# State updates moved into the attention block, state products last, and value products added on TensorE

### What is the reference?

```python
def _attn_ref(r, k, v, w, u):            # 2 batches, 8 heads, 768 tokens, 48 channels a head
    for t in range(S):
        cur = einsum('bhd,bhe->bhde', u * k[t], v[t])
        y[t] = einsum('bhd,bhde->bhe', r[t], state + cur)
        state = w * state + einsum('bhd,bhe->bhde', k[t], v[t])

def _moe_ref(x, p, w1, w2):              # x is y, 1536 tokens x 384; 4 experts, 1024 wide
    for e in range(4):
        out += p[:, e:e + 1] * (relu(x @ w1[e]) @ w2[e])      # p: shares normalized over experts

def _moe2_ref(x, w_in, w_out):           # 2048 wide
    return elu(x @ w_in) @ w_out
```

### Which lines change?

`update` leaves its place between the expert's steps. In units 0 to 3 it stands ahead of the value products, and from unit 4 on between them and the score products. Its additions go to the two banks of psW (units 0 to 4) or of psA, none to psY. The products with the carried states follow both halves of the score products, each waiting for its own state, and the next scores wait for all states. On VectorE `states` moves from behind the masks to behind the dots from unit 4 on, and `queries` is made one unit earlier. In units 0 to 5 TensorE adds the two value products in PSUM (two plain products with the identity for each half, in place of one transpose), and GpSimd leaves its addition out. Two of the three fillers `keep_warm` go, units 1 to 3 are copied out in one piece, and the first `move_tail` waits for three units.

```diff
--- before.py
+++ after.py
@@ -55,6 +55,7 @@
 TABLES = 2 + SC.bit_length() - 1
 MOVES = 2 * KT * 16
 EARLY = 6
+ADDED_BY_PE = 6
 WHI_AT = [2, 3, 3, 4, 4, 5, 5, 6]
 WLO_UNIT = [3, 4, 4, 5, 5, 6, 6, 7]
 assert D <= HP and KT * (HP - D) == D and THIRDS * TW == S and LW <= 512 and TW + 2 * D <= 512 and LW + 2 * D <= 512
...
@@ -134,8 +135,7 @@
         ks = sb("ks", [P, 2, 2, D2])
         rk = sb("rk", [P, 2, 2, D2])
         q = sb("q", [P, 2, 2, 2])
-        vv = sb("vv", [P, 2, 2, D2])
-        vq = sb("vq", [P, 2, 2, 2, HP])
+        vv = sb("vv", [P, 2, 2, 2, 2, HP])
         am = sb("am", [P, 2, LW])
         st = sb("st", [DP, GP, PARTS + 1, D])
         dpn = sb("dpn", [P, TOK // P, E])
...
@@ -255,7 +255,7 @@
 
         def heads_of(u):
 
-            split = 0 < u < GP or u % GP == GP - 1
+            split = u % GP == GP - 1
             return [slice(0, D), slice(HP, DP)] if split else [slice(0, DP)]
 
         def x_unit(k, u, rows):
...
@@ -269,7 +269,7 @@
         def added(u, i):
 
             c, odd = divmod(i, 2)
-            bank, at = (psY, TW) if not odd else (psW2[0], 0) if u <= LAG else (psA[0], LW)
+            bank, at = (psW2[odd], 0) if u <= LAG else (psA[odd], LW)
             return bank[:, at + c * D:at + (c + 1) * D]
 
         def x2_tile(k, t):
...
@@ -324,7 +324,7 @@
             def move_tail(t):
 
                 part = HP - D
-                sp.wait_ge(xlo_done, GP * t + (GP - 1 if t else 1))
+                sp.wait_ge(xlo_done, GP * t + GP - 1)
                 for hd in range(2):
                     for g in range(KT):
                         rows = slice(HP * hd + part * g, HP * hd + part * (g + 1))
...
@@ -441,19 +441,18 @@
             def values(v):
                 b = v % 2
                 wait(pool, q_done, v + 1)
+                if v >= 2:
+                    wait(pool, o_mm, 2 * v - 2)
                 for a in range(2):
                     nc.gpsimd.tensor_tensor(
-                        vv[:, a, :, :].rearrange("p c (h d) -> p (c h) d", d=D),
+                        vv[:, b, a, :, :, 0:D].rearrange("p c h d -> p (c h) d"),
                         rows(V_BEFORE if a else V_NOW, home(v)).rearrange("p c (h d) -> p (c h) d", d=D),
                         q[:, a, :, :].rearrange("p c h -> p (c h)").unsqueeze(2).broadcast_to([P, 4, D]),
                         ALU.mult).then_inc(vv_done, 1)
-                wait(pool, vv_done, 2 * v + 2)
-                if v >= 2:
-                    wait(pool, o_mm, 2 * v - 2)
-                nc.gpsimd.tensor_tensor(vq[:, b, :, :, 0:D].rearrange("p c h d -> p (c h) d"),
-                                        vv[:, 0, :, :].rearrange("p c (h d) -> p (c h) d", d=D),
-                                        vv[:, 1, :, :].rearrange("p c (h d) -> p (c h) d", d=D),
-                                        ALU.add).then_inc(vq_done, 1)
+                if v >= ADDED_BY_PE:
+                    wait(pool, vv_done, 2 * v + 2)
+                    now, old = [vv[:, b, a, :, :, 0:D].rearrange("p c h d -> p (c h) d") for a in range(2)]
+                    nc.gpsimd.tensor_tensor(now, now, old, ALU.add).then_inc(vq_done, 1)
 
             for b in range(EARLY):
                 for p in range(0, P, SC):
...
@@ -595,28 +594,40 @@
             queries(0)
             dots(0)
             keys(1)
-            for u in range(KS):
-                if 1 <= u <= NU:
+            queries(1)
+            for u in range(LAG):
+                if u:
+                    evacuate(u - 1)
+                mask(2 * u)
+                mask(2 * u + 1)
+                states(u)
+                if u == 1:
+                    gates()
+                dots(u + 1)
+                keys(u + 2)
+                queries(u + 2)
+            for u in range(LAG, KS):
+                j = 2 * (u - LAG)
+                if u <= NU:
                     evacuate(u - 1)
                 if u < NU:
                     mask(2 * u)
                     mask(2 * u + 1)
-                    states(u)
-                if u + 1 < NU:
-                    queries(u + 1)
                 t, r = divmod(u - LAG - 1, GP)
                 if t >= 0 and r == GP - 1:
                     sums(t)
-                for i in range(2):
-                    j = 2 * (u - LAG) + i
-                    if 0 <= j < JS:
-                        low_step(j)
-                    if i == 0 and u + 1 < NU:
-                        dots(u + 1)
                 if u + 2 < NU:
                     keys(u + 2)
-                if u == 1:
-                    gates()
+                if j < JS:
+                    low_step(j)
+                if u + 2 < NU:
+                    queries(u + 2)
+                if u + 1 < NU:
+                    dots(u + 1)
+                if u < NU:
+                    states(u)
+                if j < JS:
+                    low_step(j + 1)
             dve.wait_ge(w0_free, 2 * TG)
             dve.sem_inc(w_free, KT)
 
...
@@ -810,11 +821,8 @@
             def update(u):
 
                 pe.wait_ge(ks_done, u + 1)
-                if u >= 1:
-                    pe.wait_ge(st_done, states_to(u - 1))
-                    pe.wait_ge(xlo_done, u)
                 if u > LAG:
-                    pe.wait_ge(am_done, 2 * u + 1)
+                    pe.wait_ge(am_done, 2 * u + 2)
                 for c in range(2):
                     for swap in range(2):
                         for i in range(2):
...
@@ -843,12 +851,21 @@
 
             def local(a):
                 u, c, t, g = chunk(a)
-                y = psY[:, c * CH:(c + 1) * CH]
+                y = even_odd(psY[:, c * CH:(c + 1) * CH])
+                v_now, v_old = [vv[:, u % 2, k, c, :, :].rearrange("p h d -> p (h d)") for k in range(2)]
                 if c == 0:
-                    pe.wait_ge(vq_done, u + 1)
-                    pe.wait_ge(st_done, states_to(u))
-                pe.matmul(even_odd(y), vq[:, u % 2, c, :, :].rearrange("p h d -> p (h d)"), ident[:, :],
-                          start=(c == 0), stop=False, is_transpose=True, skip_group_check=True)
+                    if u:
+                        pe.wait_ge(xlo_done, u)
+                    if u < ADDED_BY_PE:
+                        pe.wait_ge(vv_done, 2 * u + 2)
+                    else:
+                        pe.wait_ge(vq_done, u - ADDED_BY_PE + 1)
+                if u < ADDED_BY_PE:
+                    pe.matmul(y, v_now, ident[:, :], start=(c == 0), stop=False, skip_group_check=True)
+                    pe.matmul(y, v_old, ident[:, :], start=False, stop=False, skip_group_check=True)
+                else:
+                    pe.matmul(y, v_now, ident[:, :], start=(c == 0), stop=False, is_transpose=True,
+                              skip_group_check=True)
 
             def output(a):
                 u, c, t, g = chunk(a)
...
@@ -860,22 +877,28 @@
                     b = LV[l]
                     for hd in range(2):
                         rows = slice(HB * hd, HB * (hd + 1))
-                        mm = pe.matmul(second(y[HP * hd:HP * hd + D, :], b),
-                                       vl[home(u)][rows, (l * 2 + c) * D:(l * 2 + c + 1) * D],
-                                       am[rows, a % 2, l * HB:(l + 1) * HB],
-                                       start=False, stop=(l == 0 and part(u, 2 * c) == 0),
-                                       skip_group_check=True)
-                if c == 0:
-                    pe.wait_ge(r0_done, u + 1)
-                for i in range(2):
-                    s = part(u, 2 * c + i)
+                        pe.matmul(second(y[HP * hd:HP * hd + D, :], b),
+                                  vl[home(u)][rows, (l * 2 + c) * D:(l * 2 + c + 1) * D],
+                                  am[rows, a % 2, l * HB:(l + 1) * HB],
+                                  start=False, stop=False, skip_group_check=True)
+
+            def carried(u):
+
+                g = u % GP
+                pe.wait_ge(r0_done, u + 1)
+                for i in range(PARTS):
+                    s, c = part(u, i), i // 2
+                    y = psY[:, c * CH:(c + 1) * CH]
                     if s:
+                        if i:
+                            pe.wait_ge(st_done, states_to(u, i - 1))
                         for hd in range(2):
                             rows = slice(HP * hd, HP * hd + D)
-                            mm = pe.matmul(y[rows, SC * i:SC * (i + 1)], st[rows, g, s % (PARTS + 1), :],
-                                           r0[rows, u % 2, c * CH + SC * i:c * CH + SC * (i + 1)],
+                            mm = pe.matmul(y[rows, SC * (i % 2):SC * (i % 2 + 1)], st[rows, g, s % (PARTS + 1), :],
+                                           r0[rows, u % 2, SC * i:SC * (i + 1)],
                                            start=False, stop=True, skip_group_check=True)
-                mm.then_inc(o_mm, 1)
+                    if i % 2:
+                        mm.then_inc(o_mm, 1)
 
```

(27 more changed lines are left out.)

### What did one profiled run look like?

The page is one execution under the profiler, slowest core; times in us unless marked ns, Lnnn a source line. Parts: engine busy times, 40 slices in busy tenths (PEclk is TensorE's granted clock), DMA queues, the critical chain, the costliest instruction groups (busy, mean ns, idle before and its releaser), DMA issues.

```text
span 711.0 us, 14575 instructions
## 1 busy us (share of the span) xinstructions
PE 699.2 (98%) x5731; PEld 596.4 (84%) x5731; DVE 337.8 (48%) x797; ACT 174.2 (24%) x306; POOL 201.0 (28%) x256
## 2 busy tenths in 40 slices
PE   8899999999999999999999999999999999999998
PEld 5699999999998888888888888888878888788886
DVE  6876676767422233141314142432465455645454
ACT  1231111111133111231111321213342324422232
POOL 8797565545434000350000420003500003400000
PEclk9999999999999999999999999999999999999999
DMA  8836643444154000140000320001400002001011
GB/s 227 233 116 191 204 113 101 129 134 121 38 183 130 0 0 0 44 133 0 0 0 0 88 88 0 0 0 37 140 1 1 0 0 66 22 1 44 1 43 44
DMA packets 26398, 47.53 MB, mean 67 GB/s; under 512 B 4160, under 2 KB 15728, under 8 KB 26224
## 3 DMA queue, kind: packets, MB, share of 16 engines
q1 hardware_dynamic: 26352, 46.89, 22.4%
HBM read 43.31 MB, written 2.38 MB: 64 GB/s over the span
## 4 chain that ended last, share of the span: by engine, by line
PE 95%; DVE 3%; ACT 1%; issue 1%; POOL 0%; DVEq 0%
PE psW L806 11%; PE psW L808 10%; PE psW L807 10%; PE psH L806 8%; PE psH L807 8%; PE psH L808 8%; PE psA L808 6%; PE psA L807 6%; PE psA L806 6%; PE psY L863 4%; PE psY L808 4%; PE psY L806 4%; PE psY L807 4%; PE psA L839 4%; PE psY L875 1%; PE psY L850 1%
## 5 line engine op out<-in xcount | busy, mean ns | idle before, releaser
L407 POOL TENSOR_TENSOR w_lo<-raw,w_hi 128x768 fp32r<-128x768 f32 x48 | 90.2, 1894 | 351.7 <-ACT w_hi L699 351.7
L806 PE MATMUL psW<-h_hi,w_hi 128*128 128x512 f32 (+1 forms) x384 | 138.2, 360 | 1.9 <-DVE h_lo L668 1.9
L808 PE MATMUL psW<-h_hi,w_lo 128*128 128x512 f32 (+1 forms) x384 | 134.1, 349 | 0.0
L807 PE MATMUL psW<-h_lo,w_hi 128*128 128x512 f32 (+1 forms) x384 | 134.0, 349 | 0.0
L806 PE MATMUL psH<-x,w_hi 128*128 (+1 forms) x324 | 111.3, 344 | 0.0
L807 PE MATMUL psH<-x,w_hi 128*128 (+1 forms) x324 | 110.8, 342 | 0.0
L808 PE MATMUL psH<-x,w_lo 128*128 (+1 forms) x324 | 110.7, 342 | 0.0
L806 PEld LDWEIGHTS psW<-h_hi,w_hi 128*128 128x128 f32 x384 | 72.3, 188 | 15.0 <-issue 2.7
L808 PEld LDWEIGHTS psW<-h_hi,w_lo 128*128 128x128 f32 x384 | 72.4, 188 | 9.4
L807 PEld LDWEIGHTS psW<-h_lo,w_hi 128*128 128x128 f32 x384 | 72.4, 188 | 9.2
L628 DVE SCALAR_TENSOR_TENSOR h_lo<-psA,h_hi 128x512 fp32r<-128x512 f32 x36 | 24.9, 692 | 102.1 <-ACT h_hi L721 102.1
(11 more groups left out here) (112 smaller groups left out, 1014.5 us busy)
## 6 DMA issues: line engine op xcount, KB each, us to landing
raw<-in_w_units SPq DMA_DIRECT2D x48, 384.0 KB, 3.1
arena<-in_rows SPq DMA_DIRECT2D x20, 288.0 KB, 2.8
arena<-in_v_l SPq DMA_DIRECT2D x20, 240.0 KB, 3.6
arena<-p_scratch SPq DMA_DIRECT2D x1, 2304.0 KB, 8.6
out<-acc SPq DMA_DIRECT2D x9, 256.0 KB, 2.1
arena<-in_k_t SPq DMA_DIRECT2D x20, 112.0 KB, 2.0
arena<-in_r_t SPq DMA_DIRECT2D x20, 112.0 KB, 2.5
arena<-in_rows SPq DMA_DIRECT2D x40, 48.0 KB, 2.8
```

Source lines behind the costliest of these rows:

```text
L407: nc.gpsimd.tensor_tensor(w_lo[:, f, :], raw[:, f % RAW, :], w_hi[:, f, :].bitcast(F32), ALU.subtract).then_inc(w_done, 1)
L806: pe.matmul(o, a_hi, b_hi, start=start, stop=False, skip_group_check=True)
L807: pe.matmul(o, a_hi, b_lo, start=False, stop=False, skip_group_check=True)
L808: return pe.matmul(o, a_lo, b_hi, start=False, stop=stop, skip_group_check=True)
```

### What were the times without the change?

| | |
|---|---|
| time, median of 3 runs | 712.65 us (711.77 to 713.32) |
| the profiled execution | 712.83 us, span 711.0 us |
| TensorE (PE) busy | 699.2 us, 98% |
| VectorE (DVE) busy | 337.8 us, 48% |
| GpSimd (POOL) busy | 201.0 us, 28% |
| ScalarE (ACT) busy | 174.2 us, 24% |
| PE busy in 18 to 40 us | 19.09 of 22 us |
| PE busy in 60 to 80 us | 19.53 of 20 us |
| PE busy in 100 to 200 us | 100 of 100 us |
| granted TensorE clock, 0 to 18 us, and from 18 us | 0.91, and 1.00 |

### What was predicted before the run?

TensorE bounds the first 200 us: a chain in units 0 to 3, always busy from unit 4. 3.5 + 4 + 0.5 - 0.8 - 6.5 = 0.7 us gained, likeliest put at 2: 710.6 us, 8 in 10 within 704.5 to 716.0.

### What happened to the run time?

Run time stayed within half a per cent, up by 0.34%.

The changed kernel takes 713.94 us (median of 16 runs, 711.95 to 715.72) where the kernel before takes 711.53 us (16 runs, 710.25 to 713.32). The ratio is 1.0034, with a 95% interval of 1.0024 to 1.0044: slower by 2.4 us. The profiled execution has a span of 713.9 us, 2.9 us more than before; both profiled executions are longer than the median of their kernel (715.68 and 712.83 us).

A forecast was written before the change was run, and what follows sets the result against it.

The forecast's parts named there:

- should run ahead: GpSimd in the steady units: without the early additions it would get ahead, though its dots input had ended 2 us into the block.
- the ordinary units: State additions behind low step, queries and dots on VectorE: in these units they come just in time, no cost put.
- The way to the other side: GpSimd stays late, state products wait 0.2 us and more behind dots every unit: 716 us; slower in all 0.25.
- The update beside other narrow products: TensorE, steady units: the update's 16 matmuls cost 0.2 us there; 0.2 us back in each of 20 units, 4 us.
- The start: Units 0 to 3: shorter chain before the output product, so the first expert step, at 36.83 us, comes 3.5 us earlier.
- a wait for states: Unit 4: state additions pushed back on VectorE make TensorE wait 0.9 us, part of 6.5 us in all.
- The two units with four plain products: Units 4 and 5 on TensorE: values by four plain products in place of two transposes cost 0.8 us together.
- The tiles' first units: Four units: VectorE's sums, about 1 us, and a later first step delay the states; some 1.4 us waiting each.

### Why was the prediction wrong?

I had forecast 710.6 us, 2 us less than the 712.65 us known then, with a chance of 0.52 for faster. The kernel took 713.94 us beside 711.53: inside the range (704.5 to 716.0), but 2.4 us slower.

**The main cause.** On VectorE the change put a unit's states behind the dots of the next unit and the keys of the one after, and in the same unit it made TensorE's state products and next scores wait for those states. Dots and keys are fed by a loop in which TensorE has no part: GpSimd's products, its queries for the states, the load of r and k that waits for them, the load of rows that stands behind that load in the queue, and GpSimd again. The loop took 8.04 us a unit before (96.46 us for twelve) and 8.41 us in the changed kernel; TensorE alone needs 7.77 us for a changed unit. Tied to the loop, TensorE took 100.88 us for twelve units while GpSimd's products took 100.87 us. With the states put ahead of the dots alone the kernel took 711.5 us; with them ahead of all work for coming units 709.1 us; and with VectorE's order left alone and only the rows' load put ahead of the r and k load 711.2 us. That the new order's wait for this loop made the kernel slower is shown by these three. The old kernel with nothing but the dots put ahead of its states took 747.5 us: there the tie sets the pace too, but by a longer loop, which holds the states and the queries as well.

**The step that failed** is the sentence that without its early additions GpSimd "should run ahead", so that the dots would not wait. Its products for unit 8 did come 3.4 us earlier (61.01 us against 64.39). But from there on GpSimd is not limited by its own work: from 42 to 198 us it idled 58.1 us in 16 waits for rows, up to 4.6 us at a time, and the kernel before had shown that too, with 50.2 us in 15 such waits. I took a wait of GpSimd for slack. It was a step of a loop with the same pace as TensorE, and what had kept it harmless was only that the old order asked for its result a unit later: there the dots waited even longer for GpSimd's products, 25.5 us against 12.8, and TensorE lost nothing by it in a steady unit. In the sum I had put nothing for the ordinary units, where the states were to come just in time; over the nine ordinary units from 9 to 19 the changed kernel lost 4.8 us beside the 7.77 us of a unit in which nothing waits. The way to the other side that I named, state products held behind dots that GpSimd feeds, is the one that came; I had it at 716 us and thought it the less likely one.

**Where the saved time went.** The update beside other narrow products was to save 0.2 us a unit; a unit in which nothing waits became 0.33 us shorter (8.10 to 7.77 us), by this and the rest of the new order together. In the steady units of the changed kernel none of it was left, since the loop, at 8.0 us a unit, was a second limit right behind TensorE. With the states free but the loop whole, twelve units still took 96.76 us, as before the change (96.79), so what made that kernel 2.6 us faster than the old one does not show in them; with the rows' load also put ahead of the r and k load they took 92.92 us, and the kernel 706.7 us, 0.9908 of the old one's time. The loads alone turned in the old kernel gave a ratio of 0.9989 (0.9980 to 0.9999) and left TensorE's pace as it was (96.72 us): there TensorE was the limit. So the change's saving was real and needed the loop cut to be worth anything.

**The start** came out as forecast by luck. The first expert step came 3.45 us earlier than in the trace of the kernel before (3.5 forecast), but that trace had a granted clock of 0.72 from 12 to 18 us. In two other executions with the same program up to that step the clock was 1.00 there, the step came 2.1 to 2.4 us sooner, and the lead of the changed kernel is 1.0 to 1.3 us. How much of the difference the clock made is not shown. What followed was wrong in either case: the step had waited 2.02 us for the moved rows, the granted clock was 0.63 for the next 3.5 us, and unit 4 took 7.82 us from its first expert step, where it had taken 5.44. None of that was a wait for states, for which I had put 0.9 us. At its end the changed kernel was 1.00 us ahead of the one trace and 1.4 us behind the better start. The two units with four plain products also cost more than the 0.4 us each that I had put: unit 5 took 8.45 us, 0.68 us over a unit with two transposes.

**The tiles' first units** were to cost 1.4 us each, as VectorE's own sums and a later first expert step push the states back. In the changed kernel the four (8, 12, 16 and 20) cost 0.5 to 1.4 us, 3.7 us in all. VectorE's own work alone does not make that: with the states ahead of the dots, but sums, keys, low step and queries where the change put them, units 8 and 16 took 7.76 and 7.87 us, though units 12 and 20 took 9.19 and 8.15 (in unit 12 the dots of the unit before had waited 2.35 us for GpSimd, and all behind them was late). With sums and the first low step still ahead of the states, but nothing that waits for loads, and the rows loaded first, all four took 7.66 to 7.85 us.

The Trainium skill says in "TensorE: Matmul & The Clock Gate", in its section on the array's architectural detail, that VectorE's queue is strictly first in, first out. The trace agrees: in unit 16 the update that the states add was on TensorE at 137.71 us, and the states still began only when the dots were through, at 139.66 us. The Trainium skill's "Perfetto Trace Analysis" says, on the tensor engine's instructions, that the end of a matmul in a profile is estimated; here PE reads 20.00 of 20 us busy from 140 to 160 and from 160 to 180 us in the changed kernel, while its twelve state products in unit 16 were strung out over 0.90 us (sixteen took 0.45 us where nothing held them), so a full busy share hid these waits.

What stays open: why the loop itself ran slower in the changed kernel. At the old loop's 8.04 us a unit, a TensorE tied to it would have kept about its old pace of 8.07; so, by this estimate, the 4.1 us that it lost over twelve units are the lengthening, and the tie alone would only have taken the saving. The loop's period goes with the tie: 8.41 us in the changed kernel, 8.24 with the states ahead of the dots, 8.06 with them ahead of the keys too. From the issue of the r and k load to GpSimd's next products it was 5.43 us on average over eight units (9 to 16), before the change 5.08 us, while GpSimd's own part, from the products to the queries for the states, took 2.9 us in both. No run tells what delayed the landing.

### What carries over to other kernels?

Before a wait is moved, follow what the engine does ahead of it in its own order back to the loads: an operation that is cheap in busy time (0.55 us of dots) can carry the pace of a whole loop through other engines. An engine that idles is not one that runs ahead; find what ends its idle time, and whether that closes a loop, and compare the loop's period with the bottleneck's (8.04 and 8.10 us here) before counting on time saved at the bottleneck. Put work that waits for loads behind work that the bottleneck waits for, and loads that are wanted first ahead of loads that wait longer. A time read from a single trace holds that execution's luck: before a difference between two starts is booked, compare the granted clock of both.

### What did the runs show of the hardware?

A wait of TensorE cost more than its length. After 2.02 us of waiting for moved rows the granted clock was 0.63 over the next 3.5 us (a matmul of 256 columns every 0.21 us, then 0.12 again); after a wait of 2.15 us, in the kernel in which GpSimd added all values, it was 0.67 over 4 us and 0.50 over the next 4 us. With the states ahead of the dots, and with all work for coming units behind the states, waits of 1.59 and 2.19 us before the first expert step were followed by 0.68 and 0.61 from 34 to 38 us. The kernel before waits up to 1.5 us at a time in its early units, and its granted clock is 1.00 from 18 us on. Executions differ too: from 12 to 18 us it was 0.72 in the trace of the kernel before, and 1.00 in two others with the same program up to there. The two levels are 2.4 and 1.2 GHz; a mean between them is a stretch that has both.

A plain fp32 product with the identity took twice a transpose's time: in unit 5 the four stood 0.22 us apart (45.62, 45.84, 46.06 and 46.29 us), where the two transposes of a later unit together take 0.22 us of the chain of waits.
